# Linear attention and two MLPs on one core: second weights of two pairs issued earlier, one reciprocal moved between copies

## The edit

Two edits. SyncE issues `load_dn(22)` at the up step of pair 21 and `load_dn(23)` at the up step of pair 22, each ahead of that step's raw blocks and store; before, both were issued at the down steps 20 and 21, that is behind that block and store. Each load still waits for the down results of pair 20 (for 22) and of pair 21 (for 23). On VectorE the last piece of the last inversion leaves its place behind the sums of pair 1's up products and stands in the down step of pair 0, at i == 3, between two copies into x.

```diff
@@ SyncE
                     ahead = 2 if n == 0 else prepared_beside(n)
+                    if PAIRS[0] <= n < Q2 and n + 1 < Q2 and ahead is not None:
+                        load_dn(n + 1)
                     if ahead is not None:
                         if prepared_up(ahead) + 2 < PREP_UP and prepared_up(ahead) + 2 not in (PAIRS[0], PAIRS[0] + 1):
                             load_blocks(prepared_up(ahead) + 2)
...
                 elif kind == "down":
                     if n + 2 < QS:
                         if prepared_dn(n + 2) is None:
-                            load_dn(n + 2)
+                            if not (n + 2 < Q2 and prepared_beside(n + 1) is not None):
+                                load_dn(n + 2)
@@ VectorE
                         if i == 4 and n == 1:
                             invert(UNITS - 1, 1, 1)
-                            invert(UNITS - 1, 1, 2)
...
                         if seven(q):
                             sum_seven(q, i)
                             continue
+                        if q == 0 and i == 3:
+                            invert(UNITS - 1, 1, 2)
                         sum_up(q, i)
```

## The computation

```python
def phi(x):                                        # _attn_ref
    proj = np.einsum('bhsd,df->bhsf', x, w_phi)
    proj = proj - np.max(np.abs(proj), axis=-1, keepdims=True)
    return np.concatenate([np.exp(proj), np.exp(-proj)], axis=-1)
q_p, k_p = (phi(q), phi(k))
kv = np.einsum('bhsf,bhsd->bhfd', k_p, v)
z = np.sum(k_p, axis=2)
num = np.einsum('bhsf,bhfd->bhsd', q_p, kv)
den = np.einsum('bhsf,bhf->bhs', q_p, z)[..., None] + 1e-06
x = num / den                                      # to (2304, 512)

h = x @ w_in                                       # first MLP, d_ff 2048
r = np.maximum(h, 0.0)
x = (r * r) @ w_out

gate = 1.0 / (1.0 + np.exp(-(x @ w_gate)))         # second MLP, d_ff 1536
out = (gate * (x @ w_val)) @ w_out2
```

## The kernel as it stood

| | |
|---|---|
| median of 3 executions | 986.21 us (985.99 to 986.83) |
| profiled execution: its own time / its span | 986.12 us / 984.3 us |
| TensorE matmul busy | 976.0 us (99%) |
| VectorE busy | 632.8 us (64%) |
| ScalarE busy | 427.8 us (43%) |
| GpSimd busy | 651.3 us (66%) |
| granted TensorE clock | 1.0 |
| DMA, mean over the span | 215 GB/s |

### Its profile

One profiled execution on the slowest core, in us unless ns is written; L12 is line 12 of the kernel. 1 busy time (PEld: TensorE's weight loads), 2 busy tenths in 40 slices (PEclk: granted clock), 3 DMA queues, 4 the chain that ended last, 5 costly groups with the idle time before them and its releaser, 6 DMA issues.

```text
span 984.3 us, 15505 instructions
## 1 busy us (share of the span) xinstructions
PE 976.0 (99%) x5678; PEld 930.7 (95%) x5678; DVE 632.8 (64%) x1017; ACT 427.8 (43%) x723; POOL 651.3 (66%) x658
## 2 busy tenths in 40 slices
PE   8999999999999999999999999999999999999998
PEld 8999999899999999999999999999899999999997
DVE  6888888965445587765784455565555555555555
ACT  6777777884546254453444622332221113111110
POOL 5965555699998796995869998999912332421111
PEclk9999999999999999999999999999999999999999
DMA  7344443627759777647754547876985655765531
GB/s 208 99 146 140 141 141 117 235 65 258 278 220 352 314 270 295 214 185 285 282 212 157 210 160 261 312 291 225 351 286 209 224 213 192 237 252 195 193 118 65
DMA packets 50796, 211.85 MB, mean 215 GB/s; under 512 B 22688, under 2 KB 24736, under 8 KB 36384
## 3 DMA queue, kind: packets, MB, share of 16 engines
q1 hardware_dynamic: 50496, 210.62, 59.3%
q10 hardware_dynamic: 224, 0.23, 0.1%
HBM read 148.44 MB, written 62.39 MB: 214 GB/s over the span
## 4 chain that ended last, share of the span: by engine, by line
PE 91%; POOL 4%; DVE 3%; DMA 1%; issue 1%; SPq 0%; DVEq 0%; POOLq 0%
PE ab_ps L924 18%; PE y_ps L974 15%; PE d_ps L924 12%; PE y_ps L970 9%; PE b_ps L924 7%; PE num_ps L841 6%; PE proj_ps L741 5%; PE kv_ps L762 5%; PE a_ps L924 5%; PE y_ps L945 5%; PE q_tr_ps L823 2%; PE b_ps L945 1%; POOL g_split L440 1%; DMA dn_w<-dn_kept 1%; PE a_ps L945 1%; DVE den L1284 1%
## 5 line engine op out<-in xcount | busy, mean ns | idle before, releaser
L440 POOL TENSOR_TENSOR g_split<-hid,g_split 128x384 fp32r<-128x384 f32 x128 | 126.6, 1023 | 204.0 <-ACT g_split L1193 197.2
L924 PE MATMUL ab_ps<-x_ops,up_w 128*128 128x384 f32 x1140 | 216.5, 335 | 0.4 <-DVE hid L1387 0.4
L924 PEld LDWEIGHTS ab_ps<-x_ops,up_w 128*128 128x128 f32 x1140 | 199.9, 188 | 1.9 <-DVE hid L1387 0.7
L1443 DVE TENSOR_TENSOR x<-y_ps,x 128x384 f32<-128x384 f32 (+1 forms) x194 | 119.7, 619 | 98.0 <-PE y_ps L970 51.6
L974 PE MATMUL y_ps<-dn_w,g_split 128*128 128x512 f32 x648 | 149.9, 390 | 0.0
L974 PEld LDWEIGHTS y_ps<-dn_w,g_split 128*128 128x128 f32 x648 | 121.4, 188 | 24.8
L924 PE MATMUL d_ps<-x_ops,up_w 128*128 128x384 f32 x720 | 144.1, 334 | 0.0
L924 PEld LDWEIGHTS d_ps<-x_ops,up_w 128*128 128x128 f32 x720 | 126.5, 188 | 0.0
L970 PE MATMUL y_ps<-g_split,dn_w 128*128 128x384 f32 x672 | 118.8, 334 | 1.6 <-DMA dn_w<-dn_kept 1.2
L970 PEld LDWEIGHTS y_ps<-g_split,dn_w 128*128 128x128 f32 x672 | 116.6, 188 | 2.2 <-DMA dn_w<-dn_kept 1.5
L1399 DVE TENSOR_TENSOR hid<-ab_ps,hid 128x384 f32<-128x384 f32 x114 | 63.6, 558 | 80.7 <-PE ab_ps L924 80.4
(11 more groups left out here) (105 smaller groups left out, 1675.7 us busy)
## 6 DMA issues: line engine op xcount, KB each, us to landing
up_w<-up_kept SPq DMA_DIRECT2D x40, 1792.0 KB, 7.5
up_kept<-up_w SPq DMA_DIRECT2D x20, 1792.0 KB, 9.0
dn_w<-dn_kept SPq DMA_DIRECT2D x28, 1024.0 KB, 4.8
dn_kept<-dn_w SPq DMA_DIRECT2D x14, 1024.0 KB, 6.7
d_raw<-w_out SPq DMA_DIRECT2D x20, 512.0 KB, 5.0
dn_w<-sum_kept SPq DMA_DIRECT2D x10, 1024.0 KB, 7.0
sum_kept<-x SPq DMA_DIRECT2D x12, 512.0 KB, 4.1
q_in<-q_t SPq DMA_DIRECT2D x8, 576.0 KB, 4.0
```

Source lines behind the costliest of these rows:

```text
L440: nc.gpsimd.tensor_tensor(g_split[:, q % 2, 1, at, :], hid[:, u % 3, at, :], g_split[:, q % 2, 0, at, :].bitcast(F32), ALU.subtract).then_ ...
L924: mm = nc.tensor.matmul(bank[side(u)], up_w[u % 3][:, wp, a, k * P:(k + 1) * P], x_ops[:, i, xp, k, :], start=i < 3 and k == 0 and m == 0, ...
L1443: nc.vector.tensor_tensor(to, of, to, ALU.add).then_inc(y_summed, 1)
```

## Expected

TensorE, busy 976.0 of 984.3 us, was taken to bound the kernel nearly everywhere. Gains of 0.69 us (pair 0) and 1.43 us (pair 23) sum to 2.12: 986.21 - 2.12 = 984.1 us, between 983.6 and 985.3.

## On the chip

Run time stayed within half a per cent, down by 0.22%.

| | before | after |
|---|---|---|
| median, executions | 986.21 us, 22 | 984.51 us, 22 |
| lowest to highest | 985.92 to 992.98 us | 983.69 to 985.89 us |
| profiled execution: time / span | 986.12 / 984.3 us | 984.51 / 982.7 us |

The ratio after to before is 0.9978, with a 95% interval of 0.9968 to 0.9988. Against the bound at which the prediction put its 0.215% this is its outcome "the same", not "faster".

The account below looks back on a forecast made before the run.

Parts of the forecast that it names:

- the bound at which the prediction put its 0.215%: Whole kernel: the forecast fall of 2.12 us, 0.215%, was put right at the bound between faster and the same.
- the same: Outcome case for the whole kernel's time, given a chance of 0.45.
- faster: Outcome case for the whole kernel's time, given a chance of 0.52.
- The sum of the two, 2.12 us: TensorE's idle time at pair 0 and pair 23: gains of 0.69 and 1.43 us, giving 984.1 us.
- The reciprocal at the first product of the second weights: Second product of pair 0: one reciprocal fewer before the first y_ps copy lets TensorE's fourth result start undelayed; 0.69 us.
- GpSimd's last division: Pair 0, second product: the final division starts only at 224.73, so the moved reciprocal costs it nothing.
- The load of pair 23: Pair 23's weights: waiting only for pair 21's results, they land by 555.3, five us early; gain 1.43 us.
- The term that was mis-sized: Pair 23's weight wait: two pairs took 18.07 us against 16.64 undisturbed, so 1.43 us to gain.
- that nothing later seems to take the sum back: Rest of the kernel after the two places: the whole 2.12 us was expected to reach the end.
- The strongest rival of the prediction, GpSimd's pace in the second MLP: Second MLP: GpSimd's last operand leaves 0.5 us; further slips lose most of the second gain, about 985.2; no separate chance.

## Review

### Why the prediction was right, and where its sum was too large

The prediction was 984.1 us with a range of 983.6 to 985.3; the median of 22 executions is 984.51, against 986.21 before. The time fell because the change removed two idle stretches of TensorE, and both went as was said. The sum of the two, 2.12 us, was 0.42 too large, and with it the chances leaned the wrong way: 0.52 went to "faster" and 0.45 to "the same", and a fall of 0.17% is the latter.

- **The reciprocal at the first product of the second weights.** It was said that one reciprocal less ahead of the first copy out of y_ps lets TensorE start its fourth result in time, and that the moved one fits between the copies: 0.69 us. The trace after has this product at 8.32 us instead of 9.01, and with only this half of the change the kernel took 985.37 us against 986.12, a gain of 0.75. GpSimd's last division started 6.33 us behind the start of the product, before 6.31: it lost nothing, as was said.
- **The load of pair 23.** It was said that, issued behind the results of pair 21 alone, it lands five us early, worth 1.43 us. It landed even earlier, at 549.9 us, 5.0 us after its issue, for a use at about 560.4; the pairs 22 and 23 took 16.64 us instead of 18.07. With only the two loads moved the kernel took 984.90 us, with the load of pair 23 alone 984.78. That this load is the whole gain, and the one of pair 22 none of it, was right.
- **The term that was mis-sized.** 1.43 us was read from one trace. In three traces of kernels without the earlier load the lost time was 1.43, 1.34 and 1.13 us, with 10.30, 10.19 and 10.00 us from issue to landing. The mean, 1.30, would have given a sum of 1.99.
- **The step that did not hold in every execution: that nothing later seems to take the sum back.** Between the two places nothing did: all ten traces took 324.78 to 324.81 us there. Behind pair 23 the kernel before needed 414.02 us to the end, and four traces of the changed kernel 414.04, 414.20, 414.27 and 415.70. The last is of a group of about a third of its executions (12 of 34); in the 22 it lies 1.1 us above the others. In that one VectorE's gate product of pair 28 took 3.75 us beside GpSimd's differences for the next token block, and TensorE waited 1.17 us for VectorE's sums. With these differences cut to 32 columns the product took 0.96 us, 10 of 10 executions were at 984.75 or below, and the distance to the kernel before, cut alike, was 1.88 us. Of the 1.68 us that this execution needed more behind pair 23 than the kernel before, the wait is 1.17; the rest is not told apart. The group explains about 0.2 of the missing 0.42 us, an estimate from the 22 executions, whose median without it is 984.34. It does not explain all: on a second chip the changed kernel's median is 984.77 us, without its upper group 984.72, and that is still only 1.40 below 986.12. The strongest rival of the prediction, GpSimd's pace in the second MLP, had looked at one of the two engines in the right stretch, but at the wrong moment: GpSimd's last operand still came 1.40 us before its use.
- **What the Trainium skill says of this meeting.** The Trainium skill, in the section "SBUF: two separate sides" of "SBUF — State Buffer", says that a GpSimd instruction that reads SBUF and a VectorE operation with two SBUF inputs exclude each other for whole instructions, and that the one that starts first holds the ports. The traces agree that one of the two stands still: 1.81 beside 3.08 us, or 3.75 beside 2.02. The blocked product, though, let more than one GpSimd instruction pass: it began at 689.45, and GpSimd ran on without a gap until 692.38.
- **What stays open.** Which part of the rest is the mis-sized wait, which a later start and which chance is not shown. The five traces with the whole change (one with the differences cut) begin the first product of the second weights at 218.30 to 218.93 us, mean 218.59, the other five at 218.11 to 218.42, mean 218.29. The difference arises in the first few microseconds, well ahead of both edits' places, and whether the change has a part in it is not settled. Whether the change makes the meeting at pair 28 likelier is argued, not shown. Behind 570 us it moves TensorE and VectorE 1.6 us forward and GpSimd 0.4, so that in the trace after the product begins 0.8 us ahead of the second pair of differences, where before it began 0.3 us behind their start. The kernel before has such groups too. On the second chip 10 of its 29 executions are at 986.58 to 986.90 us, 0.8 above the rest by medians, where the changed kernel has 3 of 10 that lie 0.75 above the rest. No trace was taken of an upper execution of the kernel before, so whether it meets the same wait is open, and on that chip the groups explain none of the shortfall.

### What to carry to other kernels

Where one engine is busy 99% of the span, look for its few idle stretches by name and measure each by the distance between starts: here two of them made the whole gain. Measure such a wait in more than one trace: the larger of the two was 1.43, 1.34 and 1.13 us. A load that waits only for its buffer should not stand in the queue behind transfers that wait for another engine. And when a gain moves one engine against another, look for elementwise work of VectorE and GpSimd that now meets, and take several executions: a meeting that goes either way shows as two groups of times and may be absent from the one trace at hand. Cutting the suspected work down, in both kernels, tests whether the meeting is the cause.

### What the runs showed of the hardware

- A VectorE product of two SBUF operands (128x768) took 0.96 us beside an idle GpSimd, 1.0 to 2.4 at two places beside a busy one in the other traces, and 3.75 at worst, with GpSimd going on through the wait. GpSimd's two differences took 2.0 us when VectorE waited and 2.7 to 3.1 when they had to. Both outcomes came in the same program at the same place.
- The same load of 1 MB took 4.7 to 5.2 us to land when nothing was issued just before it, and 10.0 to 10.3 behind a block and a store that were issued less than 1 us before it.
- The first product of the second weights started anywhere from 218.11 to 218.93 us in ten traces, from differences in the first few microseconds, and nothing behind it took that back: the 325 us that follow that product agree within 0.03 us.
